# Attention, routed experts and SoLU on one core: the up products of an expert tile taken as pairs

### Which function is being tuned?

```python
for e in range(E):                       # E = 8, D = 512, F = 1024
    mask = e_idx == e
    if not mask.any():
        continue
    h = np.maximum(x[mask] @ w1[e], 0.0)               # up, then ReLU
    out[mask] = gate_w[mask, None] * (h @ w2[e])       # down
```

### What was edited?

The rows' high and low parts lie side by side (`xT[:, c, 0, :]` high, `xT[:, c, 1, :]` low). In all expert tiles but the first, a block of `w1_hi` is loaded once and both parts stream through it as one product of 512 columns; `w1_lo` by the high part stays a product of 256. A chunk of hidden units now fills a bank: its first half holds the sum of high by high and low by high weights, its second half the product with the low rows. ScalarE copies the second halves of a group to `h_rest`, VectorE adds them to the first halves into `h_sum`, ScalarE makes `reluT_hi` from `h_sum`, and VectorE makes `reluT_lo`. Two pairs of banks take turns, so group g waits for the sum of group g-2 (`sum_ok`). Where the expert changes, each half of the split of `w2` stands before the copy of group 0 or 1 on ScalarE and before its sum on VectorE. There, before, both halves stood ahead of all ReLUs.

```diff
-        xT_hi = small("xT_hi", [P, KD, W], F32R)
-        xT_lo = small("xT_lo", [P, KD, W], F32R)
+        xT = small("xT", [P, KD, 2, W], F32R)
+        xT_hi, xT_lo = xT[:, :, 0, :], xT[:, :, 1, :]
+        h_rest = at("h_rest", [P, KF, W], d_next[0])
         reluT_hi = small("reluT_hi", [P, KF, W], F32R)
+        h_sum = at("h_sum", [P, KF, W], d_next[0])
         reluT_lo = small("reluT_lo", [P, KF, W], F32R)
...
+        hT_pair = [bank34, bank12]
...
+            def up_pair(t):
+                for h in range(2):
+                    eng.wait_ge(xT_hi_ok[h], t + 1)
+                    eng.wait_ge(xT_lo_ok[h], t + 1)
+                for f in range(KF):
+                    g, chunk = f // 2, slice(f * P, (f + 1) * P)
+                    if f % (KF // 2) == 0:
+                        eng.wait_ge(w1_lo_ok[f // (KF // 2)], t + 1)
+                    if f % 2 == 0 and g >= 2:
+                        eng.wait_ge(sum_ok, t * 4 + (g - 2))
+                    both = hT_pair[g % 2][:, f % 2, :]
+                    for c in range(KD):
+                        if c == KD - 1:
+                            eng.matmul(both[:, 0:W], w1_lo[:, c, chunk], xT_hi[:, c, :], start=False, stop=False)
+                        last = eng.matmul(both, w1_hi[:, c, chunk], xT[:, c, :, :].rearrange("p a t -> p (a t)"),
+                                          start=(c == 0), stop=(c == KD - 1))
+                        if c < KD - 1:
+                            eng.matmul(both[:, 0:W], w1_lo[:, c, chunk], xT_hi[:, c, :], start=False, stop=False)
+                    if f % 2 == 1:
+                        last.then_inc(upT_done[g], 1)
...
             def expert_tile(t):
                 down_tile(t)
-                up_tile(t)
+                up_pair(t)
                 tile_transposed(t + 1)
...
+            def rest(t, g):                                     # ScalarE
+                eng.wait_ge(upT_done[g], t + 1)
+                if g == 0:
+                    eng.wait_ge(y_done[1], t)
+                eng.activation(h_rest[:, 2 * g:2 * g + 2, :], hT_pair[g % 2][:, :, W:2 * W], ACT.Copy).then_inc(rest_ok, 1)
+            def relu(t, g):
+                eng.wait_ge(sum_ok, t * 4 + g)
+                eng.activation(reluT_hi[:, 2 * g:2 * g + 2, :], h_sum[:, 2 * g:2 * g + 2, :], ACT.Relu).then_inc(relu_hi_ok[g], 1)
...
+            def halves_summed(t):
+                turn = first_of(t)
+                down_half(t, turn, 0)
+                rest(t, 0)
+                down_half(t, turn, 1)
+                rest(t, 1)
+                for g in range(2, KF // 2):
+                    relu(t, g - 2)
+                    rest(t, g)
+                relu(t, KF // 2 - 2)
+                relu(t, KF // 2 - 1)
...
+            def add_up(t, g):                                   # VectorE
+                eng.wait_ge(rest_ok, t * 4 + g)
+                eng.tensor_tensor(h_sum[:, 2 * g:2 * g + 2, :], hT_pair[g % 2][:, :, 0:W], h_rest[:, 2 * g:2 * g + 2, :],
+                                  ALU.add).then_inc(sum_ok, 1)
+            def split(t, g):
+                eng.wait_ge(relu_hi_ok[g], t + 1)
+                eng.scalar_tensor_tensor(out=reluT_lo[:, 2 * g:2 * g + 2, :], in0=h_sum[:, 2 * g:2 * g + 2, :], scalar=0.0,
+                                         in1=reluT_hi[:, 2 * g:2 * g + 2, :].bitcast(F32),
+                                         op0=ALU.max, op1=ALU.subtract).then_inc(relu_lo_ok[g], 1)
+            def halves_summed(t):
+                turn = first_of(t)
+                for g in range(2):
+                    cut_down_half(t, turn, g)
+                    add_up(t, g)
+                for g in range(2, KF // 2):
+                    add_up(t, g)
+                    split(t, g - 2)
+                split(t, KF // 2 - 2)
+                split(t, KF // 2 - 1)
```

More of the change, by code:

```diff
@@ L329, in attention_moe_solu_kernel @@
         bank12 = ctx.enter_context(nc.psum_tensor("bank12", [P, 2, HALF], F32))
-        bank3 = ctx.enter_context(nc.psum_tensor("bank3", [P, HALF], F32))
-        bank4 = ctx.enter_context(nc.psum_tensor("bank4", [P, HALF], F32))
+        bank34 = ctx.enter_context(nc.psum_tensor("bank34", [P, 2, HALF], F32))
+        bank3, bank4 = bank34[:, 0, :], bank34[:, 1, :]
         bank567 = ctx.enter_context(nc.psum_tensor("bank567", [P, 3, HALF], F32))
@@ L421, in attention_moe_solu_kernel @@
         upT_done = [sem(f"upT_done{g}") for g in range(KF // 2)]
+        rest_ok = sem("rest_ok")
+        sum_ok = sem("sum_ok")
         relu_hi_ok = [sem(f"relu_hi_ok{g}") for g in range(KF // 2)]
@@ L1279, in first_of @@
                 return eng.value_load(fresh_i[0:1, col(t)], min_val=0, max_val=E)
[L1281 to L1285, removed]
             def up_ready(t):
@@ L1290, in up_ready, with down_half @@
                     cut_up_hi(t, turn)
+            def rest(t, g):
[6 more added lines that the diff above has]
+                eng.activation(reluT_hi[:, 2 * g:2 * g + 2, :], h_sum[:, 2 * g:2 * g + 2, :], ACT.Relu).then_inc(relu_hi_ok[g], 1)
+            def down_half(t, turn, g):
+                half = slice(g * KF // 2, (g + 1) * KF // 2)
+                with eng.If(turn):
+                    eng.wait_ge(w2_in, turn * 16)
+                    eng.wait_ge(y_done[1], t)
+                    eng.activation(w2_hi[:, half, :], raw_down[:, half, :], ACT.Copy).then_inc(w2_hi_ok[g], 1)
+            def halves_summed(t):
[9 more added lines that the diff above has]
+                relu(t, KF // 2 - 1)
             def expert_tile(t):
-                down_ready(t)
-                relu_hi(t)
+                y_out(t)
+                halves_summed(t)
                 tile_hi(t + 1)
@@ L1446, in copy_values @@
                                 v_lay[:, :, :, :].rearrange("s b h d -> s (b h) d")).then_inc(v_copied, 1)
+            eng.sem_inc(rest_ok, 3)
+            eng.sem_inc(sum_ok, 3)
             steps = [0]
@@ L1598, in first_of, with cut_down_half @@
                 return eng.value_load(fresh_i[0:1, col(t)], min_val=0, max_val=E)
+            def cut_down_half(t, turn, g):
+                half = slice(g * KF // 2, (g + 1) * KF // 2)
+                with eng.If(turn):
+                    eng.wait_ge(w2_hi_ok[g], turn)
+                    eng.tensor_tensor(w2_lo[:, half, :], raw_down[:, half, :], w2_hi[:, half, :].bitcast(F32), ALU.subtract)\
+                       .then_inc(w2_lo_ok[g], 1)
+                    if g == 1:
+                        eng.wait_ge(w2_lo_ok[1], t + 1)
+                        eng.sem_inc(raw_free[1], 1)
+                with eng.Else():
+                    eng.wait_ge(w2_lo_ok[g], t)
+                    eng.sem_inc(w2_lo_ok[g], 1)
+            def add_up(t, g):
[17 more added lines that the diff above has]
+                split(t, KF // 2 - 1)
             def split_next(t, turn):
                 split_lo(t, turn, cut_up_lo, w1_lo_ok, raw_free[0])
-                split_lo(t, turn, cut_down_lo, w2_lo_ok, raw_free[1])
             def expert_tile(t):
-                relu_lo(t)
+                halves_summed(t)
                 tile_lo(t + 1)
@@ L1646, in _ @@
             eng.sem_inc(raw_free[1], 1)
-            expert_tile(0)
+            relu_lo(0)
+            tile_lo(1)
+            split_next(1, first_of(1))
             with eng.Fori(1, MIN_TILES - 1) as t:
```

### Where does the old version spend its time?

One profiled execution on the slowest core, in us unless ns is written; L12 is line 12 of the kernel. 1 busy time (PEld: TensorE's weight loads), 2 busy tenths in 40 slices (PEclk: granted clock), 3 DMA queues, 4 the chain that ended last, 5 costly groups with the idle time before them and its releaser, 6 DMA issues.

```text
span 1104.6 us, 20734 instructions
## 1 busy us (share of the span) xinstructions
PE 1059.6 (96%) x7552; PEld 925.4 (84%) x7552; DVE 553.0 (50%) x1394; ACT 379.6 (34%) x608; POOL 294.4 (27%) x348
## 2 busy tenths in 40 slices
PE   5999993999999999999999989999999999999998
PEld 4788882899999999999999978888888888888886
DVE  6577778621142211112411136676667766776665
ACT  3766641311141211122411213433343333433342
POOL 2787402264446510001101001211112121212110
PEclk8999996899999999999999999999999999999999
DMA  8877515661133111211111011111111111111110
GB/s 282 341 282 279 208 58 226 223 248 55 45 117 115 43 53 47 50 38 38 57 47 58 19 40 38 38 47 38 47 38 47 38 47 38 42 43 38 47 39 29
DMA packets 45834, 100.15 MB, mean 91 GB/s; under 512 B 15584, under 2 KB 18656, under 8 KB 45280
## 3 DMA queue, kind: packets, MB, share of 16 engines
q1 hardware_dynamic: 24832, 51.17, 12.6%
q0 software_dynamic: 9728, 28.39, 8.3%
q10 hardware_dynamic: 11232, 20.01, 4.9%
HBM read 65.80 MB, written 33.76 MB: 90 GB/s over the span
## 4 chain that ended last, share of the span: by engine, by line
PE 91%; DVE 5%; issue 2%; ACT 1%; DMA 1%; SPq 0%; POOL 0%; POOLq 0%; ACTq 0%; DVEq 0%
PE bank L996 7%; PE bank L998 7%; PE bank L997 7%; PE bank L1083 6%; PE bank L1013 6%; PE bank L1012 6%; PE bank L1017 6%; PE bank L1088 6%; PE bank L1084 6%; PE bank L1064 6%; PE bank L1060 6%; PE bank L1059 6%; PE bank L893 4%; PE bank L866 3%; PE bank L1074 3%; PE bank L876 2%
## 5 line engine op out<-in xcount | busy, mean ns | idle before, releaser
L1565 DVE SCALAR_TENSOR_TENSOR reluT_lo<-bank,reluT_hi 128x512 fp32r<-128x512 f32 x76 | 51.9, 691 | 311.8 <-ACT reluT_hi L1254 310.0
L996 PE MATMUL bank<-xT_hi,w_hi 128*128 128x256 f32 x608 | 172.1, 283 | 1.4 <-DVE xT_lo L1558 1.4
L998 PE MATMUL bank<-xT_hi,w_lo 128*128 128x256 f32 x608 | 172.1, 283 | 0.0
L997 PE MATMUL bank<-xT_lo,w_hi 128*128 128x256 f32 x608 | 172.1, 283 | 0.0
L1012 PE MATMUL bank<-w_hi,reluT_hi 128*128 128x512 f32 x304 | 120.2, 395 | 0.0
L996 PEld LDWEIGHTS bank<-xT_hi,w_hi 128*128 128x128 f32 x608 | 116.6, 192 | 2.3 <-issue 1.6
L1013 PE MATMUL bank<-w_lo,reluT_hi 128*128 128x512 f32 x304 | 118.5, 390 | 0.0
L997 PEld LDWEIGHTS bank<-xT_lo,w_hi 128*128 128x128 f32 x608 | 116.6, 192 | 0.7
L998 PEld LDWEIGHTS bank<-xT_hi,w_lo 128*128 128x128 f32 x608 | 116.7, 192 | 0.0
L1083 PE MATMUL bank<-wout_hi,hidT_hi 128*128 128x512 f32 x288 | 115.5, 401 | 1.0 <-ACT hidT_hi L1336 1.0
L1084 PE MATMUL bank<-wout_lo,hidT_hi 128*128 128x512 f32 x288 | 112.6, 391 | 0.0
(11 more groups left out here) (207 smaller groups left out, 1991.0 us busy)
## 6 DMA issues: line engine op xcount, KB each, us to landing
raw<-in_moe_w_dram SPq DMA_DIRECT2D x6, 2048.0 KB, 9.4
y_slot<-y_res ACTq DMA_DIRECT2D x38, 256.0 KB, 2.0
k_raw<-in_k_dram SPq DMA_DIRECT2D x12, 768.0 KB, 9.5
v_raw<-in_v_dram SPq DMA_DIRECT2D x12, 768.0 KB, 11.6
x_tok<-x_pair ACTq DMA_DIRECT2D x4, 2304.0 KB, 7.9
q_raw<-in_q_dram SPq DMA_DIRECT2D x6, 1152.0 KB, 10.2
y_slot<-zero_row SPq DMA_DIRECT2D x1, 3584.0 KB, 18.8
q_raw<-in_q_dram SPq DMA_DIRECT2D x6, 384.0 KB, 10.3
```

The costliest lines, as they stand in the source:

```text
L996: eng.matmul(hT_bank[g][:, f % 2, :], w1_hi[:, c, chunk], xT_hi[:, c, :], start=(c == 0), stop=False)
L997: eng.matmul(hT_bank[g][:, f % 2, :], w1_hi[:, c, chunk], xT_lo[:, c, :], start=False, stop=False)
L998: last = eng.matmul(hT_bank[g][:, f % 2, :], w1_lo[:, c, chunk], xT_hi[:, c, :], start=False, stop=(c == KD - 1))
```

### What were the times without the change?

| | |
|---|---|
| Time, median of 3 runs | 1103.16 us (1102.95 to 1103.75) |
| The profiled execution: its time, its span | 1106.53 us, 1104.6 us |
| Busy: PE, VectorE (DVE), ScalarE (ACT) | 1059.6 us (96%), 553.0 us (50%), 379.6 us (34%) |
| Mean granted TensorE clock | 0.984 of full speed |
| Chain of work that ended last, by engine | PE 91%, DVE 5%, issue 2% |
| Loads of expert weights, 2048 KB each (`raw`) | 6, that is three experts with a `w1` and a `w2` each |
| `reluT_lo` on DVE from a bank, 128x512 | x76, mean 691 ns |
| `reluT_hi` on ACT from a bank, 128x512 | x76, mean 596 ns |

### What happened to the run time?

About level: a run takes 0.37% less time than it did.

The changed kernel takes 1101.62 us, median of 20 runs (1098.65 to 1103.34); the kernel before, run beside it on the same chips, 1104.88 us (1102.69 to 1108.19). The ratio is 0.9963, 95% interval 0.9953 to 0.9972: by it 4.1 us faster (3.1 to 5.2), where about 8 were forecast; the two medians lie 3.3 us apart. The profiled execution took 1101.94 us, with a span of 1100.0 us (before 1104.6).

What follows compares the result with a forecast made beforehand. TensorE was taken to bound the expert stage: 1103.2 - 9.8 (long products) + 2.4 (changes of expert) = 1095.8 us, put at 1095.3 because short products between long ones might go a little faster; range 1091.0 to 1100.0.

Steps and rivals of the forecast that it cites:

- A product of 512 costs 0.017 us less than two of 256: Up products in the expert stage: one of 512 replaces two of 256, taking 9.8 us off the path.
- 576 triples: Up, 32 in each of 18 tiles: three 256-column products become one of 512 and one of 256, 0.360 to 0.343 us.
- 1.2 us a change of expert: Up waits for a bank until VectorE's split and sum are done; two changes of expert give 2.4 us back.
- No wait at the end of up: The copy, ReLU, sum, ReLU chain takes about 2.5 us; down needs group 3 only 2.7 us after it starts.
- The strongest way to the other side: End-of-up chain holds up down, 1 us in each of 18 tiles: 18 us back, 1111 us; chance of slower 0.07.

### Why was the prediction too hopeful?

It said 1095.3 us, some 8 us under the kernel before; the change brought 4.1 us (ratio 0.9963, interval 0.9953 to 0.9972). The direction came out right by luck: the size is half of what was said, and the part that the change was credited with netted nothing. Of the distance to the measured 1101.62 us, 1.7 us are the starting point: it was the median of three runs, 1103.16 us, and twenty runs gave 1104.88.

**The main cause.** In the expert stage the gain of the long products and the new waits at the changes of expert cancel. An ordinary tile fell from 23.29 to 23.07 us, 18 x 0.22 = 4.0 us in all. The two tiles with a change of expert rose to 25.0 us, 2 x 1.9 = 3.9 us over an ordinary tile. From the first copy of results to the last one ahead of the last tile's ReLUs, 17 tiles, the two kernels took 401.45 and 401.52 us. What remains between the two profiled executions comes from elsewhere: 2.8 us in which TensorE idled at the start of the SoLU stage are gone, and 1.9 us of the SoLU stage and the end. When the kernel before lost nothing but a branch of TensorE's program that is never taken, that idle time went too, and it took 0.9965 of its time (0.9952 to 0.9978). So an edit that leaves the executed work as it is gains as much as the change.

**"A product of 512 costs 0.017 us less than two of 256", the step that failed.** It was put at 0.223 against 0.240 us, 9.8 us over 576 triples. Two errors lie in it. First, 0.223 was read as 5.35 us between two ScalarE copies, divided by 24. The first of these began 0.29 us after TensorE's next product, the second 0.20 us after it, so the distance is not TensorE's. From start to start on TensorE a product of down takes 0.2267 us; that is 0.0037 us or 2.1 us over 576. Second, the pace of a stage with long products only was used for one where long and short ones alternate. There a long product takes 0.23 to 0.24 us, a chunk of four long and four short ones 1.414 us and not 1.387: 0.0068 us a triple, 3.9 us over 576. With all products of up made 512 long, on the same operands, they ran at 0.227 us each; with the short ones moved into one row a tile took 23.00 us, so only a third of that surplus went. The surplus comes with the mix; by what mechanism stays open. Of 9.8 us remain 576 x (0.360 - 0.3535) = 3.7, or the 4.0 that the tiles show.

The Trainium skill, TensorE: Matmul & The Clock Gate, section Back-to-back issue gap, gives columns / 2.4 plus about 2.5 ns for the isolated gap between warm matmuls, by estimate 109 ns for 256 columns and 216 for 512; for a sustained stream of 512 columns it gives about 131 ns. The first has the right shape, a fixed price per product, but the trace differs from both: 120 and 227 ns, about 13 ns over the columns' time at 2.4 GHz, and on average 236 ns in the mix. The granted clock was 1.00 of full speed in these stretches of both kernels, so the clock explains none of it.

**"1.2 us a change of expert", right mechanism, undersized.** It measured 1.9 us each, 3.9 us for two where 2.4 were put, 1.5 us more. The forecast took VectorE's split from the old timeline and set it against TensorE's old start (about 534.5, while it would come earlier with every tile). In the new trace up starts 0.2 us ahead of ScalarE's copy at 533.96, but ScalarE starts the first half of `w2` only at 535.90. From that copy's start to `w2` are 1.94 us; it was 1.34 before, and the profile shows nothing that ends this idle time. TensorE then idled 1.23 us and 0.23 us as the profile counts it, and 1.4 + 0.4 us by its starts. With VectorE's split left out and ScalarE's copies still in place, the tile took 23.0 us and the kernel 3.5 us less: without VectorE's two halves of 2.3 us ahead of the sums there is no wait. The first half begins only when ScalarE's copy of 1.9 us ends, so an earlier copy might shorten the wait too; that was not tried.

**"No wait at the end of up", right.** TensorE's list of waits has only the four at the changes of expert, so down follows the transposes at once in ordinary tiles. With the long products cut in two and all handovers kept, a tile took the 23.29 us of the kernel before, to the hundredth. The strongest way to the other side that was named, 1 us lost in each tile, did not happen.

**What was not seen.** The list of waits of the kernel before had a line of 2.8 us on TensorE with no releaser, outside the changed code. The prediction took the rest of the kernel as fixed. It was there in two profiled kernels, the one before and the changed one with 256-column products, and absent in the others, also in one with 128 more instructions in the branch not taken. In both kernels that have it, a packet of 16 KB of instructions came just as TensorE ran dry (at 639.1 us in the kernel before, in an idle time from 639.2 to 642.0); in five kernels that lack it, such a packet came 0.6 to 1.8 us ahead of the transposes, and in the kernel before without the unused branch none came near. Waiting for instructions after the jump over the branch that is not taken fits this; it is not shown by a run that moves the packet alone. The 1.9 us of the later stage are open: each of its blocks of rows took 12.39 us before and 12.36 after, and 12.36 in the kernel before without the unused branch, so the pairs are not needed for that; and the changed kernel without VectorE's split, pairs and all, had 12.39 again.

### What carries over to other kernels?

Take a matmul's price from TensorE's own start-to-start distances, in a stretch with the same mix of lengths as the new code; releases on another engine carry their own offset. When fewer buffers turn the next stage's output into a wait, look at the rare tile, in which other work stands ahead of the release: two such tiles gave back what 18 had gained. Before a gain of a few tenths of a per cent is credited to an idea, compare the traces stage by stage, also where nothing was changed, try an edit that leaves the executed work alone, and look for packets of instructions beside idle time that has no releaser.

### What did the runs show of the hardware that was not expected?

- Products of 512 columns in fp32r started 0.227 us apart where all are long and on average 0.233 to 0.237 apart, by their place, in chunks where products of 256 columns stand between them, on the same operands and at a granted clock of 1.00. Short ones in that mix took 0.116 to 0.120 us on average, and 0.120 in a stream of their own.
- Leaving out a branch of TensorE's program that is never taken removed 2.8 us of idle time at the end of the expert stage, and the kernel's time fell by 0.35% (0.22 to 0.48%). Adding 128 instructions to that branch in the changed kernel brought no idle time back.
- Idle time of TensorE with no releaser (2.8 and 2.5 us) stood beside a packet of 16 KB on the instruction queue that came as TensorE ran dry, at 639.1 and 641.6 us; in the five kernels in which it came 0.6 to 1.8 us ahead of the same transposes, there was none.
